# First tail of a fused recurrent-attention and gated-MLP kernel: x transposed batch by batch, weight products that wait for a third of x, state updates behind the first parts

## The chip, the cores and the metric

The kernel runs on one core of a Trainium2 chip. The metric is the device time of one execution in microseconds: 1016.76 us before the change, the median of three runs (1016.56 to 1018.31). The core has five engines that run side by side and wait for each other through semaphores: PE (TensorE, matrix products into PSUM; its weight loads are listed as PEld), DVE (VectorE), ACT (ScalarE), POOL (GpSimd) and SP (SyncE, which here only issues DMAs). Each engine works through its own instructions in the order in which they are written.

## The reference

Three stages follow each other: a recurrent attention over 4 batches, 8 heads, 768 tokens and head size 48; a gated MLP on the 3072 tokens; a second MLP with a maximum of three products.

```python
for t in range(S):                                  # attention, y[:, :, t]
    cur = einsum('bhd,bhe->bhde', u * k_t, v_t)
    y_t = einsum('bhd,bhde->bhe', r_t, state + cur)
    state = w_t[..., None] * state + einsum('bhd,bhe->bhde', k_t, v_t)

xn  = x / sqrt(mean(x * x) + 1e-6) * rms_g          # first MLP, x = y as [3072, 384]
g   = xn @ w_gate                                   # [384, 1536]
x1  = (g * sigmoid(g) * (xn @ w_val)) @ w_out       # [1536, 384]

h   = max(max(x1 @ w1, x1 @ w2), x1 @ w3)           # second MLP, [384, 768] each
out = h @ w_out2                                    # [768, 384]
```

## The kernel before, in words

The sequence is cut into 6 tiles of 128 tokens. A tile takes the four batches in two duos of two batches. Inside a duo the recurrence is solved in 7 levels of doubling blocks: PE computes scores (`scores`, L524) from r and k, DVE rescales r (`rescale_r`, L1011) and copies masked scores into A (`take_scores`, L1035), POOL rescales k (`rescale`, L1263), DVE multiplies block decays (`double_blocks`, L1024). Then PE forms y from A and v (`attended`, L545, L550), transposes k (`k_token_major`, L563) and computes the state update from k and v (`state_update`, L572); ACT copies the transposed k back (`k_back`, L813), DVE adds the update to the state (`add_to_state`, L1111 and L1113) and adds y to its own terms (`add_y`, L1084). ACT sums squares, POOL takes the power, ACT scales (`squares` L802, `inverse_rms` L1277, `normalise` L794): that gives `xn`.

The first MLP is pipelined against the attention of the next tile. A pass takes the normalised tokens of a tile; because the first tile is split, passes 0 and 1 have 256 tokens each (duo 0 and duo 1 of tile 0) and passes 2 to 6 have 512. Before a pass, PE transposes xn into three PSUM banks, one for each third of the 384 channels (`x_transposed`, L588): the bank of the gate product, the bank of the value product, and a third one, the desk. ACT writes the high part of each third into `x_hi` with the gain applied (`x_split_hi`, L820), DVE the remainder into `x_lo` (`x_split_lo`, L1127). Each product of two values is then three products of parts (`split_products`, L505 to L507: high by high, low by high, high by low). A pass consists of 36 parts, 12 chunks of the hidden size with a gate part, a value part and an output part each (`part`, `gate_or_val`, `hidden_out`); they are laid into slots between the steps of a duo. In each chunk ACT takes the silu (L767), DVE multiplies (L983), ACT and POOL split the hidden value (L771, L1236).

The order is written out by hand: every engine has its own function `duo_steps` that calls `slot(i)` at fixed places, and `run_tile_0` orders tile 0: duo 0, then `begin(0)`, then duo 1 with two parts in each slot and `late(0)` behind the first two parts, then `end(0)`. The first tail is the stretch between duo 0 of tile 0 and duo 1: the k transposes, x of pass 0, its splits, the two state updates of batches 0 and 1, and the first gate and value parts.

The weights of the first MLP come in 18 pieces of 128x768 through three staging buffers; ACT issues the loads (`load_piece`, L741) and copies the high part (`weight_hi`, L748). For the first four pieces the low part is made by PE (`weight_rest`: the piece by the identity, L673, minus its high part by the negated identity, L675) and copied by ACT (`weight_lo`, L752); for the others DVE subtracts (`weight_piece`, L974). Semaphores that matter here: `xn_done` (scaled batches), `xt_full` (transposed thirds), `x_hi_done` and `x_lo_done` (split thirds), `kt_taken`, `u_full`, `u_taken` (state update), `wt_lo` (weight pieces ready), `gate_used`, `val_used`. The scores of level 1 in duo 1 wait for `u_taken`, because they write the PSUM that held the state update.

## Time and profile before

| | |
|---|---|
| median of 3 runs | 1016.76 us (1016.56 to 1018.31) |
| profiled execution, own time | 1015.82 us |
| span in its trace, first to last instruction | 1014.1 us |
| PE busy | 986.0 us, 97% of the span |
| DVE, POOL, ACT busy | 552.7, 407.4, 276.8 us |
| mean granted clock of PE | 0.996 of full |

The median is 0.94 us above the profiled execution's own time, which is 1.7 us above its span. Times in the rows count from the first instruction of the span. A row of the timeline gives the start, the length of one instruction or of a merged run of them, the engine, the line, the operands (result <- sources) and the count. Products in full single precision show as two passes each in PE's rows. Rows of neighbouring products overlap, since PE is pipelined: the distance of their starts is what one costs, not the length. A bracket at the end is the idle time of that engine before the row, with what ended it.

### The profile page before, as it was taken

Reading aid. Unit: us, or ns where it says so; the run is one execution under the profiler, and the core shown is the slowest. Engines: PE = TensorE matmul, PEld = TensorE weight load, DVE = VectorE, ACT = ScalarE, POOL = GpSimd, SP = SyncE. Lnnn points to the kernel's source line nnn. Section 1 sums busy time; section 2 is a strip of 40 time slices with the busy share of each in tenths; the row PEclk is TensorE's granted clock in tenths of the full one; section 3 lists DMA queues with packets and bytes.
Section 4 is the critical chain, followed back from the end, with each engine's and each line's share of the span. In section 5 each row is a group of like instructions: output and inputs, shape, how many; then the busy total and the mean of one; then the engine's idle time right before and its main releaser. Section 6 shows DMA issues by size and latency. Waiting matters only on the chain.

```text
span 1014.1 us, 16375 instructions
## 1 busy us (share of the span) xinstructions
PE 986.0 (97%) x5752; PEld 871.1 (86%) x5752; DVE 552.7 (54%) x911; ACT 276.8 (27%) x541; POOL 407.4 (40%) x396
## 2 busy tenths in 40 slices
PE   6798999999999999999999999999999999999998
PEld 5798999888888888888888888888888889898988
DVE  8897789776766767676767666233331212122221
ACT  2433232313132322323142312433321212121211
POOL 6445556455555556365555455222121211111111
PEclk9899999999999999999999999999999999999999
DMA  5643041222030402122120500222201010101000
GB/s 193 205 121 116 27 123 52 77 78 80 18 99 10 133 22 82 42 83 72 41 83 1 156 1 5 94 63 64 93 14 50 16 47 16 47 23 39 23 8 31
DMA packets 36208, 64.54 MB, mean 64 GB/s; under 512 B 4928, under 2 KB 22720, under 8 KB 36160
## 3 DMA queue, kind: packets, MB, share of 16 engines
q1 hardware_dynamic: 30288, 52.12, 16.0%
q10 hardware_dynamic: 5872, 11.80, 3.8%
q8 instruction: 28, 0.46, 0.2%
q14 instruction: 20, 0.16, 0.1%
HBM read 54.46 MB, written 9.44 MB: 63 GB/s over the span
## 4 chain that ended last, share of the span: by engine, by line
PE 90%; DVE 5%; issue 2%; POOL 1%; ACT 1%; DMA 0%; SPq 0%; DVEq 0%; POOLq 0%; ACTq 0%
PE ps_gv L505 12%; PE ps_gv L507 12%; PE ps_gv L506 12%; PE ps_sc L524 11%; PE ps_acc L505 8%; PE ps_acc L507 8%; PE ps_acc L506 8%; PE ps_desk L550 4%; PE ps_sc L505 2%; PE ps_sc L507 2%; PE ps_sc L506 2%; PE ps_desk L545 2%; PE ps_sc L572 1%; PE ps_desk L505 1%; PE ps_desk L507 1%
## 5 line engine op out<-in xcount | busy, mean ns | idle before, releaser
L1263 POOL TENSOR_TENSOR kT<-kT,wT 128x256 f32<-128x256 f32 x164 | 173.7, 1059 | 152.8 <-PE ps_sc L524 108.6
L524 PE MATMUL ps_sc<-rB,kT 128*96 128x128 f32 (+4 forms) x1152 | 153.0, 278 | 15.0 <-DVE rB L1011 8.7
L524 PEld LDWEIGHTS ps_sc<-rB,kT 128*96 128x96 f32 (+4 forms) x1152 | 144.2, 180 | 26.1 <-DVE rB L1011 12.4
L1236 POOL TENSOR_TENSOR h_lo<-act_h,h_hi 128x512 fp32r<-128x512 f32 (+1 forms) x83 | 105.1, 1266 | 105.2 <-ACT h_hi L771 100.1
L1337 POOL TENSOR_TENSOR h_lo<-h2f,h_hi 128x512 fp32r<-128x512 f32 x36 | 46.3, 1285 | 247.5 <-ACT h_hi L959 247.5
L1011 DVE TENSOR_TENSOR rB<-rB,wT 128x512 f32<-128x512 f32 x144 | 116.0, 811 | 45.1 <-PE ps_sc L524 41.0
L983 DVE TENSOR_TENSOR act_h<-act_h,ps_gv 128x512 f32<-128x512 f32 (+1 forms) x84 | 51.2, 609 | 114.7 <-PE ps_gv L507 114.2
L1035 DVE COPY_PREDICATED A<-mask,ps_sc 126x512 f32<-126x512 uint8 (+4 forms) x120 | 100.0, 834 | 0.0
L505 PE MATMUL ps_gv<-x_hi,wg_hi 128*128 128x512 f32 (+1 forms) x252 | 96.8, 384 | 1.8 <-DVE x_lo L1127 1.2
L767 ACT ACTIVATE act_h<-ps_gv 128x512 f32<-128x512 f32 (+1 forms) x84 | 44.9, 535 | 195.5 <-PE ps_gv L507 195.4
L771 ACT ACTIVATE h_hi<-act_h 128x512 fp32r<-128x512 f32 (+1 forms) x84 | 47.9, 571 | 183.5 <-DVE act_h L983 183.3
L505 PE MATMUL ps_gv<-x_hi,wv_hi 128*128 128x512 f32 (+1 forms) x252 | 96.0, 381 | 1.7 <-DVE act_h L983 1.7
L505 PE MATMUL ps_acc<-h_hi,wo_hi 128*128 128x512 f32 (+1 forms) x252 | 95.9, 381 | 0.7 <-POOL h_lo L1236 0.5
L507 PE MATMUL ps_gv<-x_hi,wg_lo 128*128 128x512 f32 (+1 forms) x252 | 91.3, 362 | 0.0
L507 PE MATMUL ps_gv<-x_hi,wv_lo 128*128 128x512 f32 (+1 forms) x252 | 91.0, 361 | 0.0
L506 PE MATMUL ps_gv<-x_lo,wg_hi 128*128 128x512 f32 (+1 forms) x252 | 90.9, 361 | 0.0
L507 PE MATMUL ps_acc<-h_hi,wo_lo 128*128 128x512 f32 (+1 forms) x252 | 90.9, 361 | 0.0
L506 PE MATMUL ps_acc<-h_lo,wo_hi 128*128 128x512 f32 (+1 forms) x252 | 90.5, 359 | 0.0
L506 PE MATMUL ps_gv<-x_lo,wv_hi 128*128 128x512 f32 (+1 forms) x252 | 90.4, 359 | 0.0
L1212 DVE TENSOR_TENSOR h2f<-h2f,ps_gv 128x512 f32<-128x512 f32 x18 | 12.4, 688 | 106.2 <-PE ps_gv L507 106.2
L505 PE MATMUL ps_acc<-x_hi,w_hi 128*128 128x512 f32 x162 | 63.0, 389 | 0.0
L506 PE MATMUL ps_acc<-x_lo,w_hi 128*128 128x512 f32 x162 | 63.0, 389 | 0.0
(143 smaller groups left out, 1909.5 us busy)
## 6 DMA issues: line engine op xcount, KB each, us to landing
kT<-in_k_channels SPq DMA_DIRECT2D x24, 256.0 KB, 3.6
wT<-in_w_channels SPq DMA_DIRECT2D x24, 256.0 KB, 4.2
rB<-in_r_channels SPq DMA_DIRECT2D x48, 128.0 KB, 2.7
kL<-in_k_tokens SPq DMA_DIRECT2D x24, 192.0 KB, 2.4
rL<-in_r_tokens SPq DMA_DIRECT2D x24, 192.0 KB, 2.5
vL<-in_v_tokens SPq DMA_DIRECT2D x24, 192.0 KB, 2.4
x_scratch<-x1s SPq DMA_DIRECT2D x6, 768.0 KB, 4.3
xn<-x_scratch SPq DMA_DIRECT2D x6, 768.0 KB, 4.4
```

The lines of the kernel that those rows point to most:

```text
L505: mm(dst, lhs[0], rhs[0], start=start, stop=False)
L506: mm(dst, lhs[0], rhs[1], start=False, stop=False)
L507: return mm(dst, lhs[1], rhs[0], start=False, stop=stop)
L524: last = mm(ps_sc[lefts, j, q * T:(q + 1) * T], kT[2 * duo + j][:, q, lefts], rights, start=True, stop=True)
L767: nc.scalar.activation(act_h[:, f % 2, toks], ps_gate[:, toks], ACT.Silu).then_inc(gate_used, 1)
L771: nc.scalar.activation(h_hi[:, f % 2, toks], act_h[:, f % 2, toks], ACT.Copy).then_inc(h_hi_done, 1)
L983: tt(hidden, hidden, ps_val[:, toks], ALU.mult).then_inc(val_used, 1)
L1011: tt(rights, rights, decay, ALU.mult).then_inc(r_scaled, 1)
L1035: nc.vector.copy_predicated(dst[lefts], every_head.broadcast_to([T - h, H, n, h]), ps_sc[lefts, j, :].rearrange("p (g n h) -> p g n h", g= ...
L1236: tt(h_lo[:, f % 2, toks], act_h[:, f % 2, toks], h_hi[:, f % 2, toks].bitcast(F32), ALU.subtract).then_inc(h_lo_done, 1)
L1263: tt(half(kT[b][:, :, :], h, 0), half(kT[b][:, :, :], h, 0), block_decay(b, h, 1), ALU.mult).then_inc(k_scaled, 1)
L1337: tt(h2_lo[:, f, :], h2f[:, f % 2, :], h2_hi[:, f, :].bitcast(F32), ALU.subtract).then_inc(h2_lo_done, 1)
```

## The change

In the first duo's weight pieces, `weight_rest` issues products over 512 and 256 columns in place of six blocks of 128. After the k transposes of the first duo PE gets five products of A with the identity into a PSUM bank that nobody reads (`keep_up`). x of pass 0 is transposed batch by batch, all three thirds of batch 0 after `xn_done` 1, then those of batch 1 after `xn_done` 2 (`first_x_transposed`). In every pass the products of the first chunk wait for the third of x that they read, not for all three (`gate_or_val`, f == 0). Both state updates of tile 0's first duo stand behind the first gate and value part (`late`), and ACT, not DVE, copies them into the state. ACT copies both transposed k back behind the high parts of x.

```diff
+        KEPT_UP = TOK // 2
...
+            def keep_up():
+                for _ in range(5):
+                    mm(ps_acc[:, 0, 0:KEPT_UP], ident[:, :], A[:, 0, :, :, :].rearrange("p q o t -> p (q o t)")[:, 0:KEPT_UP],
+                       start=True, stop=True)
+
+            def first_x_transposed(n):
+                pe.wait_ge(y_taken, 2)
+                pe.wait_ge(wt_lo, len(LO_SLOTS))
+                for b in tokens(n)[1]:
+                    pe.wait_ge(xn_done, b + 1)
+                    for c, bank in enumerate(bank_x):
+                        last = nc.tensor.transpose(bank[:, b * T:(b + 1) * T], xn[:, b, c * P:(c + 1) * P], ident[:, :])
+                        if b == 1:
+                            last.then_inc(xt_full, 1)
...
             def gate_or_val(n, f, wt, bank, used, full):
                 toks = tokens(n)[0]
-                if f == 0:
-                    after(pe, x_hi_done, n, KC, KC)
-                    after(pe, x_lo_done, n, KC, KC)
...
                 for c in range(KC):
+                    if f == 0:
+                        after(pe, x_hi_done, n, KC, c + 1)
+                        after(pe, x_lo_done, n, KC, c + 1)
...
-            def begin(n):
-                x_transposed(n)
+            def late(n):
                 state_update(0, 0, 0)
-
-            def late(n):
                 state_update(0, 0, 1)
...
-                blocks = [slice(c, c + P) for c in range(0, PIECE, P)]
-                for cols in blocks:
-                    mm(bank[:, cols], ident[:, :], src[:, cols], start=(cols.start % TOK == 0), stop=False)
-                for cols in blocks:
-                    last = mm(bank[:, cols], minus_ident, hi[:, cols], start=False,
-                              stop=(cols.stop % TOK == 0 or cols.stop == PIECE))
+                for cols in (slice(0, TOK), slice(TOK, PIECE)):
+                    mm(bank[:, cols], ident[:, :], src[:, cols], start=True, stop=False)
+                    last = mm(bank[:, cols], minus_ident, hi[:, cols], start=False, stop=True)
...
-            run_tile_0(duo_steps, weights_early, begin, late, part, end)
+            run_tile_0(duo_steps, weights_early, first_x_transposed, late, part, end)
...
-                    k_back(a, duo, 0)
                     return
...
+            def late(n):
+                for j in range(2):
+                    act.wait_ge(u_full, j + 1)
+                    for o, rows in enumerate(HEAD_ROWS):
...
+                        last = nc.scalar.activation(state[rows, j * PAIRS:(j + 1) * PAIRS, cols], u, ACT.Copy)
+                    last.then_inc(u_taken, 1)
+
             def begin(n):
                 x_split_hi(n)
+                k_back(0, 0, 0)
                 k_back(0, 0, 1)
...
-            def begin(n):
-                x_split_lo(n)
-                add_to_state(0, 0, 0)
-
-            def late(n):
-                add_to_state(0, 0, 1)
-
-            run_tile_0(duo_steps, nothing, begin, late, part_and_weights, end)
+            run_tile_0(duo_steps, nothing, x_split_lo, nothing, part_and_weights, end)
```

On PE, between the k transposes of the first duo and the first gate part, there stood before: the transposes of x third by third (L588), then the state update of batch 0 (L572).

```order
L563 MATMUL ps_sc<-ident,kT 128x128 x8
L588 MATMUL ps_gv<-ident,xn 128x128 x4
L588 MATMUL ps_desk<-ident,xn 128x128 x2
L572 MATMUL ps_sc<-vL,kT 112x96 x4
L505 MATMUL ps_gv<-x_hi,wg_hi 128x256
L506 MATMUL ps_gv<-x_lo,wg_hi 128x256
```

Two transposes of one third (both batches) came next to each other. In the changed kernel the same place holds the five products into the unread bank (L580), then the transposes of batch 0 and of batch 1 (L589), and the gate part follows at once.

```order
L564 MATMUL ps_sc<-ident,kT 128x128 x8
L580 MATMUL ps_acc<-A,ident 128x256 x5
L589 MATMUL ps_gv<-ident,xn 128x128 x2
L589 MATMUL ps_desk<-ident,xn 128x128
L589 MATMUL ps_gv<-ident,xn 128x128 x2
L589 MATMUL ps_desk<-ident,xn 128x128
L506 MATMUL ps_gv<-x_hi,wg_hi 128x256
L507 MATMUL ps_gv<-x_lo,wg_hi 128x256
```

The state update has left the place; it now stands between the first value part (products with wv) and the second gate part (wg), for both batches.

```order
L506 MATMUL ps_gv<-x_hi,wv_hi 128x256
L507 MATMUL ps_gv<-x_lo,wv_hi 128x256
L508 MATMUL ps_gv<-x_hi,wv_lo 128x256
L573 MATMUL ps_sc<-vL,kT 112x96 x8
L506 MATMUL ps_gv<-x_hi,wg_hi 128x256
```

On ACT, from the copy back of k (L813) through the high parts of x, the load issues, the first silu (L767) and a weight piece, there stood before:

```order
L813 ACTIVATE kT<-ps_sc 128x512
L820 ACTIVATE x_hi<-ps_gv,gcol 128x256 x2
L820 ACTIVATE x_hi<-ps_desk,gcol 128x256
L813 ACTIVATE kT<-ps_sc 128x512
L741 DMA x1s<-in_moe_w_out 128x2x384
L741 DMA xn<-in_moe_w_out 128x2x384
L741 DMA x1s<-in_moe_w_gate 128x768
L767 ACTIVATE act_h<-ps_gv 128x256
L748 ACTIVATE wo_hi<-x1s 128x768
L771 ACTIVATE h_hi<-act_h 128x256
```

and there stands now, with both copies of k (L820) behind x and the four copies of the state (L928) behind the weight piece (L755), ahead of the first hidden value (L778):

```order
L827 ACTIVATE x_hi<-ps_gv,gcol 128x256 x2
L827 ACTIVATE x_hi<-ps_desk,gcol 128x256
L820 ACTIVATE kT<-ps_sc 128x512 x2
L748 DMA x1s<-in_moe_w_out 128x2x384
L748 DMA xn<-in_moe_w_out 128x2x384
L748 DMA x1s<-in_moe_w_gate 128x768
L774 ACTIVATE act_h<-ps_gv 128x256
L755 ACTIVATE wo_hi<-x1s 128x768
L928 ACTIVATE state<-ps_sc 64x4x48
L928 ACTIVATE state<-ps_sc 48x4x48
L928 ACTIVATE state<-ps_sc 64x4x48
L928 ACTIVATE state<-ps_sc 48x4x48
```

The four state copies are new on ACT and gone from DVE, and the loads keep their place behind x.

## Rows read from the trace of the kernel before

**Rows 1.** Page, part 1: busy us (share of span) xinstructions.
```profile
PE 986.0 (97%) x5752; PEld 871.1 (86%) x5752; DVE 552.7 (54%) x911; ACT 276.8 (27%) x541; POOL 407.4 (40%) x396
```

**Rows 2.** Waits of PE: line <- waited for: total us, times, longest.
```profile
PE ps_sc L524 <- DVE A L1035: 5.1, 6, 1.7
PE ps_gv L588 <- ACT xn L794: 3.6, 1, 3.6
...
PE ps_gv L505 <- DVE x_lo L1127: 1.2, 1, 1.2
```

**Rows 3.** Windows: length, busy PE, PEld, DVE, ACT, POOL; PEclk, DMA, GB/s.
```profile
31.00:32.00 1.00, 0.00 (x0) 0.00 (x0) 1.00 (x3) 0.53 (x1) 0.00 (x0) 1.00 0.70 201
41.00:42.00 1.00, 0.00 (x0) 0.00 (x0) 1.00 (x2) 0.75 (x2) 1.00 (x2) 0.50 0.08 27
200.00:1010.00 810.00, 809.59 (x4329) 700.16 (x4328) 390.55 (x630) 208.75 (x394) 297.92 (x265) 1.00 0.16 51
```

**Rows 4.** Timeline of PE, first tail: start, length, instruction, [idle before].
```profile
37.76 1.05 PE L563 MATMUL ps_sc<-ident,kT 128*128 128x128 f32 x8
42.40 1.12 PE L588 MATMUL ps_gv<-ident,xn 128*128 128x128 f32 x4 [3.58 <-ACT xn L794]
...
43.73 1.68 PE L572 MATMUL ps_sc<-vL,kT 128*112 128x96 f32 x8
45.12 0.56 PE L505 MATMUL ps_gv<-x_hi,wg_hi 128*128 128x256 f32 x1
...
47.18 0.41 PE L505 MATMUL ps_gv<-x_hi,wv_hi 128*128 128x256 f32 x1
...
49.24 0.36 PE L505 MATMUL ps_gv<-x_hi,wg_hi 128*128 128x256 f32 x1
...
50.40 1.07 PE L524 MATMUL ps_sc<-rB,kT 128*126 128x128 f32 x8
...
52.25 0.28 PE L507 MATMUL ps_gv<-x_hi,wv_lo 128*128 128x256 f32 x1
52.37 0.28 PE L505 MATMUL ps_acc<-h_hi,wo_hi 128*128 128x256 f32 x1
```

**Rows 5.** Timeline of DVE, the same stretch.
```profile
43.71 0.88 DVE L1127 SCALAR_TENSOR_TENSOR x_lo<-ps_gv,gcol,x_hi 128x256 fp32r<-128x256 f32 x2 [1.56 <-ACT x_hi L820]
...
45.45 0.72 DVE L1111 COPY state<-ps_sc 64x192 f32<-64x192 f32 x2 [0.47 <-PE ps_sc L572]
...
48.80 0.42 DVE L983 TENSOR_TENSOR act_h<-act_h,ps_gv 128x256 f32<-128x256 f32 x1 [1.90 <-PE ps_gv L507]
...
53.63 0.68 DVE L1011 TENSOR_TENSOR rB<-rB,wT 128x512 f32<-128x512 f32 x1
```

**Rows 6.** Timeline of ACT, the same stretch (ACTq is its queue of DMA issues).
```profile
43.13 0.90 ACT L820 ACTIVATE x_hi<-ps_gv,gcol 128x256 fp32r<-128x256 f32 x2 [0.30 <-PE ps_gv L588]
...
43.99 0.39 ACTq L741 DMA_DIRECT2D x1s<-in_moe_w_out  x1
...
47.70 0.84 ACT L748 ACTIVATE wo_hi<-x1s 128x768 fp32r<-128x768 f32 x1
```

**Rows 7.** Timeline of PE, the fourth weight piece in the first duo.
```profile
28.56 1.50 PE L673 MATMUL ps_gv<-x1s,ident 128*128 128x128 f32 x12
29.82 0.86 PE L675 MATMUL ps_gv<-wv_hi,h_hi 128*128 128x128 f32 x6
```

**Rows 8.** Timeline of DVE, the first duo.
```profile
20.51 0.69 DVE L1011 TENSOR_TENSOR rB<-rB,wT 128x512 f32<-128x512 f32 x1 [0.38 <-PE ps_sc L524]
```

**Rows 9.** Timeline of PE, first gate products of the second pass.
```profile
110.53 0.36 PE L505 MATMUL ps_gv<-x_hi,wg_hi 128*128 128x256 f32 x1 [0.41 <-issue]
```

**Rows 10.** Timeline of DVE, low parts of x for the second pass.
```profile
109.17 0.88 DVE L1127 SCALAR_TENSOR_TENSOR x_lo<-ps_gv,gcol,x_hi 128x256 fp32r<-128x256 f32 x2 [1.88 <-ACT x_hi L820]
```

**Rows 11.** Timeline of PE, first gate products of the third pass.
```profile
193.85 0.49 PE L505 MATMUL ps_gv<-x_hi,wg_hi 128*128 128x512 f32 x1 [1.16 <-DVE x_lo L1127]
```

**Rows 12.** Timeline of DVE, low parts of x for the third pass.
```profile
191.51 1.41 DVE L1127 SCALAR_TENSOR_TENSOR x_lo<-ps_gv,gcol,x_hi 128x512 fp32r<-128x512 f32 x2 [1.12 <-ACT x_hi L820]
```

More of the change, by code:

```diff
@@ L574, in state_update @@
                 last.then_inc(u_full, 1)
-            def x_transposed(n):
-                if isinstance(n, int) and n == 0:
-                    pe.wait_ge(xn_done, 2)
-                    pe.wait_ge(y_taken, 2)
-                    pe.wait_ge(wt_lo, len(LO_SLOTS))
-                else:
-                    after(pe, xn_done, n, B)
-                    after(pe, y_taken, n, B)
-                    after(pe, gate_used, n, FC)
-                    after(pe, val_used, n, FC)
+            def keep_up():
[11 more added lines that the diff above has]
+                            last.then_inc(xt_full, 1)
+            def x_transposed(n):
+                after(pe, xn_done, n, B)
+                after(pe, y_taken, n, B)
+                after(pe, gate_used, n, FC)
+                after(pe, val_used, n, FC)
                 for c, bank in enumerate(bank_x):
@@ L639, in duo_steps @@
                     k_token_major(a, duo, 1)
+                    keep_up()
                     return
@@ L913, in part_and_weights @@
                     weight_piece(EARLY + p // 2)
+            def late(n):
+                for j in range(2):
+                    act.wait_ge(u_full, j + 1)
+                    for o, rows in enumerate(HEAD_ROWS):
+                        rows = slice(rows.start, min(rows.stop, ROWS))
+                        cols = slice(o * D, (o + 1) * D)
+                        u = ps_sc[rows, j, 0:PAIRS * 2 * D].rearrange("p (q e) -> p q e", q=PAIRS)[:, :, cols]
+                        last = nc.scalar.activation(state[rows, j * PAIRS:(j + 1) * PAIRS, cols], u, ACT.Copy)
+                    last.then_inc(u_taken, 1)
             def begin(n):
                 x_split_hi(n)
+                k_back(0, 0, 0)
                 k_back(0, 0, 1)
@@ L919, in begin @@
                     load_piece(later)
-            run_tile_0(duo_steps, weights_early, begin, nothing, part_and_weights, end)
+            run_tile_0(duo_steps, weights_early, begin, late, part_and_weights, end)
             run_tile(1, duo_steps, part, end)
```

## The prediction

> **What bounds the kernel now.** I read the busy shares of the page first: PE is busy 986.0 of 1014.1 us [rows 1], so what matters is where it isn't, or where it is slow. Next the stretches: from 200 to 1010 us PE is busy 809.59 of 810 us at full granted clock [rows 3]. Nothing that leaves PE's work alone can save time there, but anything that brings PE to 200 us earlier moves the end by the same amount. Then PE's waits [rows 2]: 3.6 us once for xn (the first tail), 5.1 us in six waits for masked scores that DVE copies (all before 200 us: in the second duo of tile 0 DVE, not PE, is the later one), 1.2 us once for the low part of x. Last the timelines around these.
>
> In the first tail PE ends the k transposes at 38.81 (37.76 + 1.05) and does nothing until 42.40 [rows 4]. In that idle time the granted clock falls from 2.4 to 1.2 GHz; at 41 to 42 us it is 0.50 [rows 3], and the rows behind it show the price: the nine products of the first gate part take 47.18 - 45.12 = 2.06 us, those of the second one 50.40 - 49.24 = 1.16 us [rows 4], back at 2.4 GHz. An earlier idle stretch, from 30.68 (29.82 + 0.86 [rows 7]) to past 32 us, left the clock at 1.00 [rows 3].
>
> **The change part by part.**
>
> *Weight pieces.* Six products of high parts over 128 columns take 0.86 us [rows 7]; as 512 and 256 columns they should take about twice and once the 0.12 us that separates two 256-column products (52.25 to 52.37 [rows 4]), so 0.36 us, with some 0.1 us of tail. I take 0.4 us less for each of four pieces, 1.6 us of PE's time; the full-precision half (1.50 us for twelve passes [rows 7]) has the same columns and is priced the same. But DVE runs nearly without a break there: its longest wait for PE behind a piece is 0.38 us [rows 8], and only such waits can be recovered. So 0.4 us earlier at xn; bounds 0 (DVE's own work hides it) and 0.6.
>
> *Unread products.* Five products over 256 columns in full precision are ten passes; a 128-column pass costs 0.11 to 0.13 us (1.07 us for eight at 50.40 [rows 4]), so ten of twice the width 2.2 to 2.7 us, from 38.81 to about 41.2. xn of batch 1 lets the transposes go at 42.40, so they delay nothing; if all else were 0.4 us earlier they still end at 41. What they buy is the clock. PE's longest stretch with no products is then from 41.2 to the first gate product near 43.9, 2.7 us with six transposes in it, in place of 3.6 us with nothing. That lies between the 1.3 us or little more that kept the clock and the 3.6 us that lost it, nearer to neither; the transposes tip me to "kept", without certainty.
>
> *Transposes by batch, waits by third.* Batch 0's three transposes go before xn of batch 1 is there. Then the first third is complete after one transpose, not two, and at full clock: the first high part, now at 43.13 [rows 6], can start 0.3 us earlier. The first low part, now at 43.71, two of them in 0.88 us [rows 5], then ends at 43.41 + 0.45 = 43.86, and PE starts on it at once. The later thirds follow 0.45 us apart, so the gate part is bounded by the last one: low part done near 44.75, three products, 45.1. The value part has no wait: 9 x 0.12 = 1.1 us, 46.2. Both state updates follow, eight passes in 1.68 us at the slow clock [rows 4], so about 0.75 us each at full: 47.7. The second gate part then starts at 47.7 in place of 49.24: 1.5 us.
>
> *State updates and what waits for them.* The scores of level 1 wait until the state copies have freed their PSUM. These now run on ACT, behind the first silu and a weight piece (0.84 us) that waits for its load. The load was issued at 43.99, the piece copied at 47.70 [rows 6]; behind x's third transpose (some 0.8 us earlier) it lands earlier or at worst as now. A copy of 192 columns should take about 0.35 us (0.36 us each on DVE [rows 5]; ACT's x_hi over 256 columns 0.45 us [rows 6]); four end near 48.9 at the latest if the piece ends by 47.5. The scores are due at 47.7 + 1.16 = 48.9 and the wait costs 0 to 0.5 us. DVE loses 2 x 0.72 us of copies [rows 5], and its product with the value part, now at 48.80 after 1.90 us of idle time, comes at 46.3. Since DVE carries the second duo, this matters more than PE's own 1.5: its rescale at 53.63 [rows 5] can move by 1.4 to 2.2 us. SP's loads of v wait for the same semaphore and move with it; they are needed tens of us later. The copies of k, moved behind x, are wanted by the state updates at 46.2 and are done near 45.3. For the tail I take the smaller of the two chains, 1.5 us; bounds 0 (load late, clock lost) and 2.2.
>
> *Waits by third in later passes.* Second pass: PE idles 0.41 us before its gate part [rows 9], which starts at 110.53; the first low part ends at 109.17 + 0.44 = 109.61 [rows 10], before PE is free. The wait goes: 0.4. Third pass: idle 1.16 us before 193.85 [rows 11]; the first low part ends at 191.51 + 0.70 = 192.21 and the second at 192.92 [rows 12], while PE is free at 193.85 - 1.16 = 192.69 and has three products for every third. All of it goes: 1.2 (0 to 1.3; the program enters its loop here, which may keep a little). Behind it PE never idles, so it stays. From pass four on nothing is to be had, since PE does not wait there.
>
> *Sum.* 0.4 + 1.5 + 0.4 + 1.2 = 3.5 us. The profiled execution's own time is 1015.82 us, so 1012.3; the median of the runs shown stands 0.94 us above it, so the median is forecast at 1013.3 us.
>
> **A rule that speaks against it.** The rows show the eight k transposes right before the idle stretch and the clock gone soon after it [rows 3, 4], which does not tell whether transposes hold the clock. The Trainium skill, "TensorE: Matmul & The Clock Gate", Part 4 (PE-mode transpose), says that transposes do not count as busy work for the clock gate. By that rule the six transposes between the unread products and the first gate product hold nothing, and the first rival below becomes likelier; no row of the kernel before decides it.
>
> **Rivals.**
>
> *The clock falls all the same.* For it: 2.7 us with only transposes is not far from 3.6; against it: the idle time is cut and products stand on both sides. Then the first gate and value parts cost 2.06 - 1.16 = 0.9 us more each, less about 0.3 that the low parts hide, so 1.5 us of PE's gain goes. DVE's relief of 1.44 us remains in part, since the silu and the product of the second chunk come later: I keep 0.5 of the tail's 1.5. Sum 2.5 us, 1014.3.
>
> *DVE absorbs it.* The tail's gain ends in the second duo, where DVE waits for weight pieces as it does now, and the two short waits of the later passes turn into waits of the same size at the next scores. For it: PE waits for DVE six times before 200 us [rows 2]. Against it: DVE itself loses work, and after the third pass no later wait exists to swallow anything. Then 0.4 + 0.5 + 0 + 1.0 = 1.9 us, 1014.9.
>
> *The added waits slow PE: slower than before.* In every pass four more products (the later thirds of the first gate and value part) get waits of their own, 28 in seven passes, and the weight load of each otherwise overlaps the product before. If each kept the pipeline from overlapping for 0.3 us, 8.4 us would be added against 3.5 saved: 1021.7. It decides from 0.13 us a place on, and gives 2 us slower from 0.2 us on. Against it: the first output product at 52.37 also stands behind waits and starts 0.12 us after the one at 52.25 [rows 4], as any other; a wait that is already met costs nothing there.
>
> **How the numbers follow.** Forecast 0.56, clock lost 0.22, absorbed 0.14, added waits 0.08. What a measurement can tell from no change is about 0.2%, 2.03 us, so faster means below 1014.73. Of the forecast nearly all lies there (0.53), of the lost clock two thirds (0.15), of the absorbed case a quarter (0.03): faster 0.71. Slower takes the part of the last rival beyond 0.2 us a place: 0.05. The rest, 0.24, is no change. The range reaches from the upper bounds, 0.6 + 2.2 + 0.4 + 1.3 = 4.5 us or 1012.3, widened by 0.6 for the scatter between the profiled execution and the runs, 1011.7, up to the absorbed case and somewhat beyond, 1015.8.
>
> **What would show it.** In the changed profile: granted clock 1.00 throughout 41 to 50 us and the first gate part spaced by the low parts (0.45 us), the value part 1.1 us; the second gate part 1.5 us or more nearer to the k transposes' end than the present 10.4 us; DVE's level 1 rescale moved by as much; no wait of PE for the low part of x at the third pass; PE's list of waits for masked scores about as long as now. Wrong would be: a stretch at 0.50 behind the transposes; scores of level 1 waiting for ACT's state copies; gate products after a met wait more than 0.12 us apart.

## The result, and the profile after

The changed kernel takes 1010.43 us, the median of four runs (1009.84 to 1011.21), against 1016.81 us of the kernel before beside it (1016.56 to 1018.31). The ratio is 0.9932 with an interval of 0.992 to 0.9944: 6.4 us less. The profiled execution took 1009.84 us, its span is 1008.1 us in place of 1014.1. That lies below the forecast range (1011.7 to 1015.8): faster, as forecast, but by 6 us and not by 3.5.

Where the 6.0 us of span went is read from one mark in every pass, the start of DVE's first low part of x (at 109.17 before [rows 10], 191.51 [rows 12] and so on), and from the start of ACT's scaling of batch 1, which gives its xn (L794 before, L801 after). Passes are counted from one here, as in the prediction: pass 2 is pass 1 of the code, and pass 3 the first with 512 tokens. The stretches add up to the span:

| stretch (us) | before | after | gained |
|---|---|---|---|
| span start to the scaling of batch 1 | 41.73 | 41.47 | 0.26 |
| from there to pass 2 (first tail and second duo) | 67.44 | 65.80 | 1.64 |
| pass 2 to 3 (second tile) | 82.34 | 80.91 | 1.43 |
| pass 3 to 4 | 113.19 | 111.78 | 1.41 |
| pass 4 to 7 | 334.57 | 333.59 | 0.98 |
| pass 7 to the end | 374.82 | 374.57 | 0.25 |

The marks of batch 1, before and after, and that of pass 2 after:

```profile
41.73 0.61 ACT L794 ACTIVATE xn<-xn,rstd 128x384 f32<-128x384 f32 x1 [0.25 <-POOL rstd L1277]
```

```profile
41.47 0.61 ACT L801 ACTIVATE xn<-xn,rstd 128x384 f32<-128x384 f32 x1 [0.25 <-POOL rstd L1287]
107.27 0.88 DVE L1144 SCALAR_TENSOR_TENSOR x_lo<-ps_gv,gcol,x_hi 128x256 fp32r<-128x256 f32 x2 [1.88 <-ACT x_hi L827]
```

2.64 of the 6.0 us lie behind the mark of pass 3: 1.41 at the wait of [rows 11], and 1.23 in passes 4 to 7, where PE was busy 99.9% of the time before [rows 3].

The page's first part, against [rows 1]: PE shows 2.5 us less busy time, though it has the unread products in addition, and DVE, POOL and ACT hardly changed.

```profile
PE 983.5 (98%) x5714; PEld 867.2 (86%) x5714; DVE 550.1 (55%) x907; ACT 278.2 (28%) x545; POOL 405.8 (40%) x396
```

PE's waits against [rows 2] (line <- waited for: total us, times, longest). The wait for x_lo is gone, that for xn is 0.9 in two pieces, and one for the high part of x is new; the six waits for masked scores are still there, about as long (5.4 for 5.1).

```profile
PE ps_sc L525 <- DVE A L1052: 5.4, 6, 1.8
...
PE ps_gv L506 <- ACT x_hi L827: 1.0, 1, 1.0
PE ps_gv L589 <- ACT xn L801: 0.9, 2, 0.6
```

The stretches, against [rows 3] (length, busy PE, PEld, DVE, ACT, POOL; PEclk, DMA, GB/s). The granted clock is 1.00 (2.4 GHz) from 41 us on, where it was 0.50 (1.2 GHz).

```profile
41.00:42.00 1.00, 0.52 (x3) 0.31 (x3) 0.89 (x2) 0.75 (x2) 1.00 (x2) 1.00 0.04 14
42.00:50.00 8.00, 6.83 (x58) 6.62 (x59) 4.19 (x8) 6.31 (x15) 2.26 (x4) 1.00 0.58 177
```

PE in the first tail, against [rows 4] (start, length, instruction, [idle before]):

```profile
37.50 1.06 PE L564 MATMUL ps_sc<-ident,kT 128*128 128x128 f32 x8
38.39 2.32 PE L580 MATMUL ps_acc<-A,ident 128*128 128x256 f32 x10
41.36 0.41 PE L589 MATMUL ps_gv<-ident,xn 128*128 128x128 f32 x2 [0.65 <-ACT xn L801]
...
43.72 0.36 PE L506 MATMUL ps_gv<-x_hi,wg_hi 128*128 128x256 f32 x1 [1.04 <-ACT x_hi L827]
...
44.15 0.32 PE L506 MATMUL ps_gv<-x_hi,wg_hi 128*128 128x256 f32 x1
...
44.54 0.32 PE L506 MATMUL ps_gv<-x_hi,wg_hi 128*128 128x256 f32 x1
...
46.02 1.72 PE L573 MATMUL ps_sc<-vL,kT 128*112 128x96 f32 x16
47.52 0.36 PE L506 MATMUL ps_gv<-x_hi,wg_hi 128*128 128x256 f32 x1
...
48.67 1.07 PE L525 MATMUL ps_sc<-rB,kT 128*126 128x128 f32 x8
```

The unread products (L580) start right behind the k transposes and end at 40.71; batch 0's transposes go at 41.36, behind 0.65 us of idle time. The first gate part starts at 43.72 and its thirds are 0.43 and 0.39 apart, the pace of the low parts. Both state updates take 47.52 - 46.02 = 1.50 us. From the end of the k transposes to the second gate part it is 47.52 - 38.56 = 9.0 us, before 10.4.

DVE, against [rows 5]: the product with the value part (L1000) at 46.28 in place of 48.80, and the rescale of level 1 (L1028) at 51.84 in place of 53.63, 1.79 us earlier.

```profile
46.28 0.42 DVE L1000 TENSOR_TENSOR act_h<-act_h,ps_gv 128x256 f32<-128x256 f32 x1 [1.32 <-PE ps_gv L508]
...
51.84 0.68 DVE L1028 TENSOR_TENSOR rB<-rB,wT 128x512 f32<-128x512 f32 x1
```

ACT, against [rows 6]: the weight piece waits 0.55 us for its load, the four state copies (L928) end at 48.43, 0.24 us ahead of the scores of level 1, which therefore don't wait.

```profile
46.07 0.84 ACT L755 ACTIVATE wo_hi<-x1s 128x768 fp32r<-128x768 f32 x1 [0.55 <-DMA x1s<-in_moe_w_out]
46.98 1.45 ACT L928 ACTIVATE state<-ps_sc 64x192 f32<-64x192 f32 x4
```

In the second and the third pass the first gate product follows the last output product at the usual distance of 0.12 us; the idle times of [rows 9] and [rows 11] are gone.

```profile
107.94 0.28 PE L508 MATMUL ps_acc<-h_hi,wo_lo 128*128 128x256 f32 x1
108.06 0.28 PE L506 MATMUL ps_gv<-x_hi,wg_hi 128*128 128x256 f32 x1
```

```profile
189.09 0.28 PE L508 MATMUL ps_acc<-h_hi,wo_lo 128*128 128x256 f32 x1
189.21 0.40 PE L506 MATMUL ps_gv<-x_hi,wg_hi 128*128 128x512 f32 x1
```

### The profile page after: what moved, and what is told of

The parts are those of the page before. It is cut to its first block, busy times and chain, and to the rows that moved or that the text cites. A ratio compares the mean times of both kernels' runs of the same rounds, so it can differ in the third digit from the quotient of the medians.

```text
span 1008.1 us, 16333 instructions
## 1 busy us (share of the span) xinstructions
PE 983.5 (98%) x5714; PEld 867.2 (86%) x5714; DVE 550.1 (55%) x907; ACT 278.2 (28%) x545; POOL 405.8 (40%) x396
## 4 chain that ended last, share of the span: by engine, by line
PE 90%; DVE 5%; issue 2%; POOL 1%; ACT 1%; DMA 0%; SPq 0%; DVEq 0%; ACTq 0%; POOLq 0%
PE ps_gv L506 12%; PE ps_gv L508 12%; PE ps_gv L507 12%; PE ps_sc L525 11%; PE ps_acc L506 8%; PE ps_acc L508 8%; PE ps_acc L507 8%; PE ps_desk L551 4%; PE ps_sc L508 2%; PE ps_sc L506 2%; PE ps_sc L507 2%; PE ps_desk L546 2%; PE ps_sc L573 1%; DVE rB L1028 1%; PE ps_desk L508 1%
## 5 line engine op out<-in xcount | busy, mean ns | idle before, releaser
L1028 DVE TENSOR_TENSOR rB<-rB,wT 128x512 f32<-128x512 f32 x144 | 117.1, 819 | 44.8 <-PE ps_sc L525 40.5
L1000 DVE TENSOR_TENSOR act_h<-act_h,ps_gv 128x512 f32<-128x512 f32 (+1 forms) x84 | 51.3, 610 | 111.2 <-PE ps_gv L508 110.8
L778 ACT ACTIVATE h_hi<-act_h 128x512 fp32r<-128x512 f32 (+1 forms) x84 | 47.9, 571 | 183.1 <-DVE act_h L1000 182.9
```

Of the source, the lines that this page charges most:

```text
L778: nc.scalar.activation(h_hi[:, f % 2, toks], act_h[:, f % 2, toks], ACT.Copy).then_inc(h_hi_done, 1)
L1000: tt(hidden, hidden, ps_val[:, toks], ALU.mult).then_inc(val_used, 1)
L1028: tt(rights, rights, decay, ALU.mult).then_inc(r_scaled, 1)
```

## The experiments

Two things had to be explained: why passes 2 to 7 gave 4.1 us in place of 1.6, and whether the tail's 1.64 us is the new order or the clock. Every kernel ran beside the kernel before on the same chip, whose median there was between 1017.32 and 1018.19 us; ratios are to that. "xn to pass 2" is the second stretch of the table above.

**Waits by third alone.** The kernel before, with no other edit:

```diff
-                if f == 0:
-                    after(pe, x_hi_done, n, KC, KC)
-                    after(pe, x_lo_done, n, KC, KC)
...
                 for c in range(KC):
+                    if f == 0:
+                        after(pe, x_hi_done, n, KC, c + 1)
+                        after(pe, x_lo_done, n, KC, c + 1)
```

> The kernel before, with only the waits by third (the first chunk's products wait for their own third of x, in every pass). Theory of the recorded prediction: the gain is the idle time that the trace of before shows in front of the second and third pass, 0.4 + 1.2 = 1.6 us, nothing from pass four on, so about 1015.2 us. Rival, from the trace of the changed kernel: from pass four on PE also stood still for 0.3 to 0.4 us in front of the gate part, which its rows hide because the lengths of neighbouring products overlap, so four more such gaps go: 0.66 + 1.4 + 1.3 = 3.3 us, about 1013.5 us, and the low parts of x of passes four to seven come earlier by 0.2 to 0.4 us more each time. In both the first tail stays as it was, with the clock at 0.50 for a while.

Measured: 1014.83 us (1013.22 to 1015.53, eight runs), ratio 0.9972 [0.9961, 0.9982], some 2.5 us: halfway between the 1.6 and the 3.3 expected, so the end time decides for neither. Its profile reached the scaling of batch 1 1.85 us late, with nothing changed ahead of it; the start scatters (below). Behind it the marks decide: pass 2 to 3 takes 81.69 us (82.34 before), and pass 3 to the end 819.95 against 822.58 before and 819.94 after. So the waits by third give 0.65 us in the second pass and all 2.6 us of the changed kernel from the third pass on.

**Waits by third only in the two split passes.** The changed kernel, with

```diff
-                        after(pe, x_hi_done, n, KC, c + 1)
-                        after(pe, x_lo_done, n, KC, c + 1)
+                        late_c = c + 1 if isinstance(n, int) and n < 2 else KC
+                        after(pe, x_hi_done, n, KC, late_c)
+                        after(pe, x_lo_done, n, KC, late_c)
```

> The changed kernel, but the waits by third only in the first two passes; from the third pass on the first chunk waits for all of x again. Theory of the recorded prediction: it loses the third pass's 1.2 us, so 1011.6 us. Rival (hidden gaps): it loses 1.4 + 1.3 = 2.7 us, so 1013.1 us, with the gate part of every later pass starting 0.5 us behind the output part's last product and not 0.23.

Measured: 1012.37 us (1011.26 to 1013.62), 0.995 [0.9937, 0.9964]. The end time again lies between the two that were expected. Pass 3 to the end is 822.22 us, 2.28 longer than in the changed kernel. The loss is where no wait is listed. PE in pass 4, first in the kernel before (last output products, first gate products):

```profile
306.50 0.40 PE L507 MATMUL ps_acc<-h_hi,wo_lo 128*128 128x512 f32 x1
307.00 0.49 PE L505 MATMUL ps_gv<-x_hi,wg_hi 128*128 128x512 f32 x1
307.33 0.40 PE L506 MATMUL ps_gv<-x_lo,wg_hi 128*128 128x512 f32 x1
```

Lengths of 0.40 us overlap at a distance of 0.23, so the gap is covered: 306.50 to 307.00 is 0.27 us more than the usual distance, and 307.00 to 307.33 is 0.10 more, together 0.37, and no bracket appears. DVE shows what it waited for: the third low part ends at 306.76, 0.24 us before the product goes.

```profile
304.70 1.41 DVE L1127 SCALAR_TENSOR_TENSOR x_lo<-ps_gv,gcol,x_hi 128x512 fp32r<-128x512 f32 x2 [1.82 <-ACT x_hi L820]
306.02 0.74 DVE L1127 SCALAR_TENSOR_TENSOR x_lo<-ps_desk,gcol,x_hi 128x512 fp32r<-128x512 f32 x1
```

In the changed kernel the distances are 0.24 and 0.23 at the same place; the interval from pass 4 to 5 is 0.37 us shorter (113.13 to 112.76).

```profile
301.76 0.40 PE L508 MATMUL ps_acc<-h_hi,wo_lo 128*128 128x512 f32 x1
302.00 0.39 PE L506 MATMUL ps_gv<-x_hi,wg_hi 128*128 128x512 f32 x1
302.23 0.39 PE L507 MATMUL ps_gv<-x_lo,wg_hi 128*128 128x512 f32 x1
```

And in this experiment, with the wait for all thirds back in pass 4, the gap is back, 0.41 and 0.30:

```profile
303.26 0.40 PE L508 MATMUL ps_acc<-h_hi,wo_lo 128*128 128x512 f32 x1
303.67 0.47 PE L506 MATMUL ps_gv<-x_hi,wg_hi 128*128 128x512 f32 x1
303.97 0.40 PE L507 MATMUL ps_gv<-x_lo,wg_hi 128*128 128x512 f32 x1
```

The profile's share of busy time had been taken as proof that PE doesn't wait. The Trainium skill, "Perfetto Trace Analysis", Identifying the Most-Contended Engine, warns that matmul busy time is no good measure of how close a kernel is to the roofline, since matmuls are pipelined; these rows agree that it misleads, with a wait of 0.37 us in pass 4 under a busy share of 99.9%.

**No unread products.** The changed kernel without its call of `keep_up`:

```diff
-                    keep_up()
```

> The changed kernel without the five unread products. Theory 'the clock is what they buy': PE has nothing from the k transposes' end until xn, the granted clock falls to 0.50 and the first products run at half rate: 0.9 us for each of the first two parts and 0.7 us for each state update at most, partly hidden, so 1.0 to 2.0 us slower than the changed kernel. Rival 'the transposes by batch and the later idle stretch are short enough': clock stays at 1.00, no difference (within 0.3 us).

Measured: 1012.62 us (1012.61 to 1013.24), 0.9955 [0.9941, 0.9968]. PE stood idle from 39.12 to 41.92, the clock fell at 42.48 and came back at 49.31, and xn to pass 2 took 68.04 us against 65.80. The rows show PE busy 1.11 of 3 us, and then a granted clock of 0.53:

```profile
38.00:41.00 3.00, 1.11 (x10) 0.88 (x9) 2.90 (x6) 2.06 (x7) 0.59 (x1) 1.00 0.72 197
42.00:49.00 7.00, 5.92 (x28) 5.31 (x29) 2.61 (x6) 3.91 (x8) 1.99 (x2) 0.53 0.50 169
```

So the five products are worth 2.2 us in the profile, more than the whole gain of the tail: without them the new order is 0.6 us slower than the old order with a fallen clock (67.44).

**Unread products alone.** The kernel before, with

```diff
+            def keep_up():
+                for _ in range(5):
+                    mm(ps_acc[:, 0, 0:KEPT_UP], ident[:, :], A[:, 0, :, :, :].rearrange("p q o t -> p (q o t)")[:, 0:KEPT_UP],
+                       start=True, stop=True)
...
                     k_token_major(a, duo, 1)
+                    keep_up()
```

> The kernel before with only the five unread products behind the k transposes. If the clock alone is worth most of the first tail's gain: clock stays at 1.00, the first gate part takes 1.1 us in place of 2.06 and the second gate part starts about 2 us earlier, DVE still copies the states, 1.0 to 2.0 us faster than before. If the order of the tail is worth most (state updates behind the first parts, copies on ACT): under 0.7 us. If the clock falls all the same: no change.

Measured: 1016.53 us (1014.96 to 1017.72), 0.9995 [0.9986, 1.0004]: no difference that can be told. Its profile is a poor witness, because there the clock fell at 38.41, ahead of the unread products (40.24) and with PE busy since 32.84, and was back at 41.83:

```profile
38.00:41.00 3.00, 3.00 (x16) 2.91 (x16) 2.79 (x6) 1.43 (x4) 0.00 (x0) 0.57 0.88 259
42.00:49.00 7.00, 5.59 (x43) 4.95 (x42) 3.53 (x8) 4.60 (x9) 2.93 (x4) 1.00 0.43 139
```

From the scaling of batch 1 (43.31) on it ran at full clock, and from there to pass 2 it took 65.98 us: the old order with the clock up is within 0.2 us of the new order, and 1.46 us shorter than before. The end time doesn't confirm that: even the eight of the eleven runs whose mean granted clock is 1.00 took 1016.08 to 1017.72 us. The profile came to the scaling 1.58 us later than the one of before; whether the unread products make that, or scatter, is not shown, and why the clock fell earlier in this kernel stays open too.

**The old order with all the rest.** The kernel before with `keep_up`, wide weight pieces and waits by third; the transposes by thirds, the state update of batch 0 ahead of the gate part and the state copies on DVE stay.

```diff
+                    keep_up()
...
-                blocks = [slice(c, c + P) for c in range(0, PIECE, P)]
+                for cols in (slice(0, TOK), slice(TOK, PIECE)):
...
+                    if f == 0:
+                        after(pe, x_hi_done, n, KC, c + 1)
```

> The kernel before with the unread products, the wide weight pieces and the waits by third, so the changed kernel without its order of the first tail: x third by third behind both batches, one state update in front of the first gate part, state copies on DVE. Theory 'the clock, not the order, makes the first tail's gain': with the clock held the first scores of the second duo start 7.2 us after the second batch's scaling, as in the changed kernel (before: 8.7), and it is at most 1.0 us slower than the changed kernel, 0.2 of it in the tail and 0.76 in the second tile, where DVE loses 0.7 us in every kernel that copies the states on DVE. Rival 'the order is worth as much as the recorded prediction says' (1.5 us from moving the state updates and transposing by batch): 1.5 us or more slower, and the scores start more than 8 us after the scaling.

Measured: 1011.7 us (1010.92 to 1013.36), 0.9939 [0.9926, 0.9953], which can't be told from the changed kernel (0.9932, and 0.9945 when run again beside it). xn to pass 2: 65.83 us. PE there:

```profile
44.81 0.66 PE L595 MATMUL ps_gv<-ident,xn 128*128 128x128 f32 x4 [2.29 <-ACT xn L799]
...
45.52 0.94 PE L573 MATMUL ps_sc<-vL,kT 128*112 128x96 f32 x8
46.51 0.36 PE L506 MATMUL ps_gv<-x_hi,wg_hi 128*128 128x256 f32 x1
...
50.67 1.07 PE L525 MATMUL ps_sc<-rB,kT 128*126 128x128 f32 x8
```

The scaling of batch 1 starts at 44.14, the scores of level 1 at 50.67: 6.5 us, in the changed kernel 48.67 - 41.47 = 7.2. The old order is even quicker on PE: its first state update stands where PE in the new order waits 1.04 us for x_hi, and the new order moves it behind the value part. That doesn't reach the end, since DVE, which copies the masked scores, is level: its first such copy starts 11.00 us behind the scaling in the old order and 10.98 in the new one. What DVE saves in copies in the new order it loses to ACT, where the four state copies stand ahead of the weight piece for which DVE then waits 1.21 us. The first row is the changed kernel, the second the old order, without that wait:

```profile
50.05 1.53 DVE L991 TENSOR_TENSOR wo_lo<-xn,wo_hi 128x768 fp32r<-128x768 f32 x1 [1.21 <-ACT wo_hi L755]
```

```profile
52.57 0.95 DVE L979 TENSOR_TENSOR wo_lo<-xn,wo_hi 128x768 fp32r<-128x768 f32 x1
```

**State copies on DVE.** The changed kernel, with ACT's `late` empty and on DVE

```diff
+            def late(n):
+                add_to_state(0, 0, 0)
+                add_to_state(0, 0, 1)
```

> The changed kernel, but DVE and not ACT copies the two state updates into the state, behind the first product of the hidden values and the weight piece. Theory 'DVE carries the second duo': its 1.44 us of copies come back into DVE's row and the end is 0.7 to 1.5 us later than the changed kernel. Rival 'DVE waits for ACT's weight pieces there anyway': the copies fill DVE's idle time in front of the second weight piece (1.21 us in the changed kernel), under 0.3 us.

Measured: 1012.32 us (1011.44 to 1014.2), 0.9956 [0.9943, 0.9969]. xn to pass 2 takes 66.11, 0.31 longer than in the changed kernel: of the 1.44 us of copies little reaches the end, about as the rival had it; the wait of 1.21 us for ACT's weight piece is gone. Pass 2 to 3 takes 81.67 in place of 80.91, far from anything the edit touches; a later experiment takes this up.

**Weight pieces in blocks of 128 columns again.** The changed kernel, with

```diff
-                for cols in (slice(0, TOK), slice(TOK, PIECE)):
+                blocks = [slice(c, c + P) for c in range(0, PIECE, P)]
```

> The changed kernel with the weight pieces of the first duo in blocks of 128 columns again, as before. Theory of the recorded prediction: 0.4 us slower than the changed kernel (bounds 0 and 0.6), because DVE is nearly without a break there. Rival 'PE is the later one': 1.2 to 1.6 us slower.

Measured: 1012.31 us (1011.59 to 1013.97), 0.995 [0.9938, 0.9963]. The scaling of batch 1 came at 43.23; in the profiles with wide pieces and the new order it came at 41.5 to 42.4, but in the old order with wide pieces at 44.14. Between the medians lie 1.2 to 1.9 us (the changed kernel has 1010.43 and, run again, 1011.12), which would fit the rival, but the intervals overlap, and three of the five runs have a mean granted clock of 0.997 or 0.998; the two at 1.00 took 1011.59 and 1011.63. What the wide pieces are worth is not settled.

**The first x by thirds.** The changed kernel with the transposes third by third again, behind `xn_done` 2:

```diff
-                for b in tokens(n)[1]:
-                    pe.wait_ge(xn_done, b + 1)
-                    for c, bank in enumerate(bank_x):
+                pe.wait_ge(xn_done, 2)
+                for c, bank in enumerate(bank_x):
+                    for b in tokens(n)[1]:
```

> The changed kernel with the first x transposed third by third behind the scaled second batch, as before, with all else as changed. Theory of the recorded prediction: the first high part starts about 0.1 to 0.3 us later, so 0.1 to 0.3 us slower; rival: the transposes of batch 0 also hold the clock, without them it falls and it is 1 us or more slower.

Measured: 1011.55 us (1010.01 to 1012.32), 0.9942 [0.993, 0.9955]. xn to pass 2 takes 65.97, so batch by batch is worth 0.17 us in the profile, as the forecast had it. The granted clock stayed at 1.00, so the transposes of batch 0 are not what holds it.

**Transposes to hold the clock.** The changed kernel, with transposes for the unread products:

```diff
-                for _ in range(5):
-                    mm(ps_acc[:, 0, 0:KEPT_UP], ident[:, :], A[:, 0, :, :, :].rearrange("p q o t -> p (q o t)")[:, 0:KEPT_UP],
-                       start=True, stop=True)
+                for _ in range(20):
+                    nc.tensor.transpose(ps_acc[:, 0, 0:P], A[:, 0, 0, 0, :], ident[:, :])
```

> The changed kernel with twenty transposes of 128x128 in place of the five unread products, of the same total length (about 2.2 us). If transposes hold the clock as products do: granted clock 1.00 through the first tail and the time of the changed kernel. If they do not count, as a rule of the Trainium skill has it (TensorE: Matmul & The Clock Gate, Part 4): the clock falls to 0.50 behind them and it is 1.0 to 2.0 us slower, as without any.

Measured: 1010.62 us (1009.72 to 1013.95), 0.9934 [0.9921, 0.9948], the time of the changed kernel. The granted clock stays at 1.00 throughout, with nothing but transposes on PE from 37.74 us to the first gate product at 43.97:

```profile
38.00:41.00 3.00, 2.98 (x28) 2.75 (x26) 2.95 (x5) 2.41 (x8) 0.89 (x2) 1.00 0.78 202
42.00:49.00 7.00, 5.71 (x49) 5.37 (x48) 4.11 (x9) 5.27 (x13) 1.68 (x2) 1.00 0.52 173
```

The Trainium skill's "TensorE: Matmul & The Clock Gate", Part 4 (PE-mode transpose), by which transposes don't count as busy for the clock gate in the same way, doesn't fit these rows: with the transposes 1.00, with nothing in their place 0.53. They kept a clock that was up; whether transposes alone would raise a low one no run shows.

**DVE's stream moved by a few instructions.** In the stretch from pass 2 to 3 the changed kernel gained 0.78 us beyond the waits by third (81.69 to 80.91), while DVE's work there is the same. Among the kernels with waits by third in pass 2 the marks split by what DVE executes before: 81.67 to 81.69 with the copies on it, 80.88 to 81.04 without them, though these came to pass 2 anywhere from 107.27 to 110.07. DVE in the kernel before and in the changed one, at a step of the second tile:

```profile
139.38 0.55 DVE L1070 TENSOR_REDUCE diag<-prod 128x8 f32<-128x384 f32 x1 [0.44 <-POOL prod L1250]
140.04 1.34 DVE L1041 TENSOR_TENSOR prod<-vL,diag 128x384 f32<-128x384 f32 x1
```

```profile
136.49 0.55 DVE L1087 TENSOR_REDUCE diag<-prod 128x8 f32<-128x384 f32 x1
137.15 0.61 DVE L1058 TENSOR_TENSOR prod<-vL,diag 128x384 f32<-128x384 f32 x1
138.22 0.82 DVE L1094 TENSOR_TENSOR xn<-xn,prod 128x384 f32<-128x384 f32 x1 [0.46 <-DVE prod L1058]
```

Before, DVE stands still for 0.44 us ahead of the reduce (L1070), and its product behind it takes 1.34 us; after, the standstill comes two instructions later, and the product (L1058) takes 0.61. The bracket names POOL's product, but that had ended at 138.92, 0.46 us ahead of the reduce. POOL's next product meets DVE's, before started 0.09 us ahead of DVE's, after 0.27 us behind it and longer (1.20 for 1.01):

```profile
139.95 1.01 POOL L1250 TENSOR_TENSOR prod<-prod,ub 128x384 f32<-128x384 f32 x1
```

```profile
137.42 1.20 POOL L1260 TENSOR_TENSOR prod<-prod,ub 128x384 f32<-128x384 f32 x1
```

The Trainium skill, "SBUF — State Buffer", SBUF: two separate sides, has the port pair that DVE and POOL share held by whichever starts first, DVE's instruction with two SBUF inputs or POOL's, for its whole length; these rows agree in that the one that starts second takes longer. What sets the place of the standstill is the question of this experiment, which puts four memsets of one column of an unused tile and two waits that are met already ahead of DVE's first step:

```diff
+            for i in range(4):
+                nc.vector.memset(spare[:, i:i + 1], 0.0).then_inc(mask_ready, 1)
+                if i % 2:
+                    dve.wait_ge(mask_ready, 1)
```

> The changed kernel with four one-column memsets and two met waits on DVE at the program's start, which puts DVE's later instructions back to about the places in its stream that they have in the kernel before; the state copies stay on ACT. Theory 'where DVE stands still for 0.45 us in the second tile depends on an instruction's place in its stream': the idle time moves back in front of the reduction, the product behind it then meets one on GpSimd and takes 1.3 us in place of 0.6, and the second tile takes 0.7 us longer (81.7 us between the low parts of the second and third pass in place of 80.9). Rival 'it comes from the state copies on DVE': 80.9 us as in the changed kernel. The end moves by 0 or 0.7 us.

Measured: 1011.89 us (1011.34 to 1012.17), 0.994 [0.9928, 0.9953]. Pass 2 to 3 takes 81.76 us, and the standstill is back ahead of the reduce:

```profile
137.04 0.55 DVE L1088 TENSOR_REDUCE diag<-prod 128x8 f32<-128x384 f32 x1 [0.44 <-POOL prod L1266]
137.69 1.33 DVE L1059 TENSOR_TENSOR prod<-vL,diag 128x384 f32<-128x384 f32 x1
```

So it isn't the work of the copies: a few short instructions, some 130 us earlier, set the place. Counted with its semaphore waits, the instruction behind the standstill is the 320th that the trace lists for DVE, in all fourteen profiles; the reduce is the 320th with the copies or the memsets, the 316th without them. Why DVE stands still there at all was not found.

The profile of this experiment holds a second scatter, near the end. From pass 7 to the end it takes 375.80 us, and 375.64 with the transposes to hold the clock, but 374.57 in the changed kernel; in these two ACT's last two load issues (`in_moe_w`) at the start of pass 7 take 1.46 to 1.79 us each in place of 0.45 and 0.46, the silu behind them comes late, and PE waits 0.91 and 0.75 us for it. No edit touches that place.

**Clock up earlier.** The changed kernel with products of the identity that nobody reads, six ahead of the first scores and three between the first levels:

```diff
+            def warm_up(count):
+                for _ in range(count):
+                    mm(ps_acc[:, 0, 0:P], ident[:, :], ident[:, :], start=True, stop=True)
...
+                if i in (2, 3):
+                    warm_up(i - 1)
...
+            pe.wait_ge(mask_step, 2 * MASKED + 2)
+            warm_up(6)
```

> The changed kernel with more unread products of the identity: six before the first scores, one and two behind the scores of the first level. All kernels so far run PE at half rate until 17.1 to 19.7 us, and the later that ends, the later the second batch's x comes (41.5 to 43.6 us). If PE's low clock at the start costs the first duo time: the clock rises before 15 us, the second batch is scaled near 40 us and the end is 1 to 2 us earlier than the changed kernel's, with less scatter. If DVE, the loads and GpSimd set the first duo: under 0.4 us. If the unread products delay the scores: later by up to 1 us.

Measured: 1010.35 us (1009.15 to 1014.4), 0.9934 [0.9914, 0.9953]. The clock rose at 9.81, fell again at 16.64 and came back at 20.05; the scaling of batch 1 at 42.37 is no earlier than in the changed kernel. Between the rise and the fall PE was busy 3.01 of the 6 us from 10 to 16:

```profile
10.00:16.00 6.00, 3.01 (x23) 2.47 (x21) 5.51 (x8) 1.69 (x3) 2.08 (x2) 1.00 0.96 326
16.50:19.00 2.50, 2.50 (x11) 1.80 (x9) 2.25 (x5) 1.41 (x3) 2.19 (x2) 0.53 0.48 176
```

**The changed kernel again**, beside the last three, with no edit.

> The changed kernel again, beside the three others: all theories expect 1010.4 us within 1 us, with runs in two groups some 1.2 us apart, as its first four runs had (1009.84, 1009.85 and 1011.02, 1011.21).

Measured: 1011.12 us (1010.86 to 1015.99), 0.9945 [0.9926, 0.9963]. So what the warm start may give, 0.8 us between the medians, is not resolved; as its clock fell again, what a clock held from the start would give stays open. No version tried is shown to beat the changed kernel.

## Why the forecast was wrong, and what of it was right

*"From pass four on nothing is to be had, since PE does not wait there"*: this step failed, and it is 1.23 of the 2.5 us by which the profile's gain of 6.0 exceeds the sum of 3.5 (0.37, 0.39, 0.22 and 0.25 in passes 4 to 7). The rest is 0.78 in the second tile, which was in no step, and 0.46 in passes 2 and 3, which were sized too small. The premise came from busy time, 809.59 of 810 us [rows 3]. PE did wait there for the last low part of x, as the rows of pass 4 show and the marks of the others bear out; the lengths of the products cover it. The rows to read were the distances of starts, as [rows 4] were read in the tail.

*Second and third pass.* Right in place and cause: the waits of [rows 9] and [rows 11] went and nothing took their place. The sizes were 0.65 for 0.4 and 1.41 for 1.2, too small for the same reason: a listed idle time of 0.41 and 1.16 begins only where the last product's overlapping length ends (0.28 us at 256 columns, of which 0.12 is its distance to the next), so some 0.16 us after the next could have gone, and the product behind the gap is followed late too (193.85 to 194.19 in the third pass, 0.34 for 0.23).

*Second tile.* 0.78 us were in no step, and came by luck: DVE has four copies fewer in its stream, and its standstill falls two instructions later, where it doesn't bring DVE's product under POOL's. The moved position is shown by the memsets; the standstill itself is not explained.

*Tail.* 1.5 us forecast, 1.64 measured; the size was right, the credit to the order was not. The forecast's terms came about one by one (first gate part 43.72, value part 1.09 us, state updates 0.75 each, second gate part 1.7 us earlier, rescale 1.79 us earlier). Yet the old order with the clock held gets the same stretch done in 65.83 us for 65.80. The gain belongs to the unread products: without them the old order takes 67.44 and the new one 68.04. In this stretch the reorder by itself is worth nothing that the runs can tell; "What they buy is the clock" was the sentence that carried the term. The stretch with no products came to 3.0 us with six transposes in it (40.71 to 43.72), and the clock held. The forecast had 2.7 there and called it nearer to neither 1.3 nor 3.6; it lies nearer to 3.6.

*Weight pieces.* 0.4 us forecast, 0.26 seen in one profile, with the clock's first rise at 17.08 before and 17.98 after. In the profiles of all kernels but the one with the early products that rise lies between 17.1 and 20.3 us, and the scaling of batch 1 between 41.5 and 44.1, so the term is inside the scatter. It may as well be larger: the kernel before with the unread products alone, with pieces in blocks of 128 columns and the rise at 17.93, came to the scaling at 43.31, 1.84 us behind the changed kernel.

*The rivals.* The clock did not fall: it is 1.00 at 41 to 42 us in every profile that had the unread products (or transposes) and the new order. That doesn't hold for every execution: of the changed kernel's ten runs one, of 1015.99 us, has a mean granted clock of 0.997; where in that run it fell is not known. DVE did not absorb the gain: every mark after it kept it. The added waits slowed nothing: with 28 of them in the kernel before, it became 2.5 us faster.

## What to carry to other kernels

On a pipelined engine a busy share of 99.9% and an empty list of waits don't say that it never waits: compare the distance of starts at each handover with the distance of neighbours, and a few tenths of a microsecond per pass come to light. Let a consumer wait for the part that it reads where the parts are made one after another; waits that are already met cost nothing here. And before a reorder is credited, try the old order with the clock held: with five products that nobody reads, 2.3 us in idle time, the old order took 65.83 us for the stretch and the new one 65.80.

## What the runs showed of the hardware

- Transposes can hold TensorE's clock as products do: with 20 of them, 2.35 us in the idle time, the granted clock stayed at 1.00; with nothing there it fell, to 0.53 on average from 42 to 49 us.
- DVE's standstill of some 0.45 us in the second tile stands ahead of the 320th instruction that the trace lists for DVE, whatever that is; by the instruction on which it falls the stretch takes about 0.8 us more or less.
- With DVE's product of 128x384 beside POOL's, the one that starts second takes longer: DVE 1.34 us as second and 0.61 as first, POOL 1.20 as second and 1.01 as first.
- The clock's first rise scatters by 3 us from profile to profile of nearly the same code (17.1 to 20.3 us; 17.98 and 18.87 in two of the same kernel), and the scaling of batch 1 came between 41.47 and 44.14 us. A difference in the start of this kernel of less than that can't be read from one profile.
